# Attention scores of two query tiles on all four quarters of the array

## The diff under test

The score matmuls are issued in another order: tile w of group 0 for both heads, then tile w of group 1 for both heads. In group 1 head 0 writes its scores to partitions 64 to 127 and head 1 to partitions 0 to 63, so the four matmuls in a row use four different quarters. The value product reads the transposed probabilities of group 1 from the exchanged columns. The numbers and shapes of all instructions stay, and so do the waits.

```diff
+        def half_of(r, g):
+
+            return QT * (r if g == 0 else 1 - r)
+
...
-                for j in range(h * 2 * GROUP, (h + 1) * 2 * GROUP):
-                    g, w = j % (2 * GROUP) // GROUP, j % GROUP
-                    for r in range(2):
-                        last = pe.matmul(scores(h, g)[D * r:D * r + QT, w * COLS:(w + 1) * COLS],
-                                         qs[s][D * r:D * r + D, j * QT:(j + 1) * QT],
-                                         ks[s][D * r:D * r + D, j * COLS:(j + 1) * COLS], start=True, stop=True)
+                for w in range(GROUP):
+                    for g in range(2):
+                        j = (2 * h + g) * GROUP + w
+                        for r in range(2):
+                            q0 = half_of(r, g)
+                            last = pe.matmul(scores(h, g)[q0:q0 + QT, w * COLS:(w + 1) * COLS],
+                                             qs[s][D * r:D * r + D, j * QT:(j + 1) * QT],
+                                             ks[s][D * r:D * r + D, j * COLS:(j + 1) * COLS],
+                                             start=True, stop=True)
...
-                            q0 = w % GROUP * P + r * QT
+                            q0 = w % GROUP * P + half_of(r, w // GROUP)
                             last = pe.matmul(pv(h)[QT * c:QT * c + QT, t, r, :],
                                              pt[h][w // GROUP][0:COLS, q0:q0 + QT],
```

## The computation

```python
k_sum = k.reshape(B, H, nb, block, D).max(axis=3)
v_sum = v.reshape(B, H, nb, block, D).mean(axis=3)
scores_l = scale * np.matmul(q, k.transpose(0, 1, 3, 2))
mask_l = np.abs(pos[:, None] - pos[None, :]) < window
scores_s = scale * np.einsum('bhsd,bhnd->bhsn', q, k_sum)
scores_s = scores_s + np.log(block)
scores_l_m = np.where(mask_l, scores_l, -1000000000.0)
scores_all = np.concatenate([scores_l_m, scores_s], axis=-1)
scores_all = scores_all - np.max(scores_all, axis=-1, keepdims=True)
a = np.exp(scores_all)
a = a / (np.sum(a, axis=-1, keepdims=True) + 1e-09)
v_all = np.concatenate([v, v_sum], axis=2)
return np.matmul(a, v_all).astype(np.float32)
```

## Baseline

| | before |
|---|---|
| median of 3 runs | 400.47 us (400.45 to 401.61) |
| profiled execution, device time | 399.14 us |
| span of its trace | 397.4 us |
| mean granted TensorE clock | 0.996 |
| PE / PEld busy over the span | 95% / 89% |
| DVE / ACT / POOL busy over the span | 48% / 35% / 52% |
| L907 matmuls | 384 records, 275 ns mean |

### Profiler output for the unedited kernel

One profiled execution on the slowest core, in us unless ns is written; L12 is line 12 of the kernel. 1 busy time (PEld: TensorE's weight loads), 2 busy tenths in 40 slices (PEclk: granted clock), 3 DMA queues, 4 the chain that ended last, 5 costly groups with the idle time before them and its releaser, 6 DMA issues.

```text
span 397.4 us, 7240 instructions
## 1 busy us (share of the span) xinstructions
PE 379.2 (95%) x2654; PEld 354.7 (89%) x2654; DVE 188.9 (48%) x469; ACT 138.6 (35%) x280; POOL 205.0 (52%) x170
## 2 busy tenths in 40 slices
PE   7688898988899999999999999999999999999996
PEld 4577787876699999999999999999888999999996
DVE  3658987799954411222113555310237646234222
ACT  1577888487980110311011123322236501111000
POOL 4778762398987760645334767751008287332000
PEclk9899999999999999999999999999999999999999
DMA  8979944334102310011000133241000010001222
GB/s 277 331 217 294 272 125 107 87 87 115 40 2 79 108 26 0 2 53 54 0 0 2 53 82 85 59 119 53 2 0 0 2 36 19 0 0 40 90 89 99
DMA packets 13882, 30.83 MB, mean 78 GB/s; under 512 B 1696, under 2 KB 5024, under 8 KB 13856
## 3 DMA queue, kind: packets, MB, share of 16 engines
q1 hardware_dynamic: 13856, 30.48, 25.5%
HBM read 27.33 MB, written 3.15 MB: 77 GB/s over the span
## 4 chain that ended last, share of the span: by engine, by line
PE 84%; DVE 7%; POOL 4%; DMA 2%; issue 2%; SPq 1%; ACT 0%; DVEq 0%; POOLq 0%
PE ps L890 75%; PE ps L907 4%; PE ps L942 2%; DMA vt<-v_t 2%; PE ps L923 2%; POOL vs L456 1%; POOL vtree L436 1%; DVE turns L786 1%; DVE wrh L659 1%; DVE xth L731 1%; DVE xtl L733 1%; DVE zr L799 1%; SPq L329 1%; DVE ang L790 1%; PE ps L981 1%
## 5 line engine op out<-in xcount | busy, mean ns | idle before, releaser
L810 DVE TENSOR_TENSOR resid<-resid,ps 128x384 f32<-128x384 f32 x32 | 17.7, 552 | 60.5 <-PE ps L890 60.5
L524 POOL TENSOR_TENSOR vnl<-vraw,vnh x12 | 16.9, 1440 | 36.7 <-ACT vnh L646 36.7
L544 ACT ACTIVATE probs<-probs,negmax 128x120 f32<-128x120 f32 x96 | 29.8, 389 | 10.0 <-DVE negmax L699 10.0
L890 PE MATMUL ps<-wsh,vnl 128*128 128x384 f32 (+1 forms) x96 | 32.1, 335 | 0.0
L890 PE MATMUL ps<-wrh,zl 128*128 128x384 f32 (+1 forms) x96 | 32.1, 335 | 0.0
L890 PE MATMUL ps<-wrh,zh 128*128 128x384 f32 (+1 forms) x96 | 32.1, 335 | 0.0
L890 PE MATMUL ps<-wsh,vnh 128*128 128x384 f32 (+1 forms) x96 | 32.1, 335 | 0.0
L890 PE MATMUL ps<-wil,zh 128*128 x96 | 32.1, 335 | 0.0
L890 PE MATMUL ps<-wsl,vnh 128*128 128x384 f32 (+1 forms) x96 | 32.1, 334 | 0.0
L890 PE MATMUL ps<-wrl,zh 128*128 128x384 f32 (+1 forms) x96 | 32.1, 334 | 0.0
L890 PE MATMUL ps<-wih,zh 128*128 x96 | 32.1, 334 | 0.0
(11 more groups left out here) (118 smaller groups left out, 1064.2 us busy)
## 6 DMA issues: line engine op xcount, KB each, us to landing
vs<-v_win SPq DMA_DIRECT2D x8, 585.0 KB, 6.2
kt<-k_t SPq DMA_DIRECT2D x8, 400.0 KB, 5.3
qs<-q_t SPq DMA_DIRECT2D x8, 384.0 KB, 5.4
vt<-v_t SPq DMA_DIRECT2D x8, 384.0 KB, 6.7
out<-resid SPq DMA_DIRECT2D x16, 192.0 KB, 1.9
raw<-w_tokr SPq DMA_DIRECT2D x8, 288.0 KB, 2.8
raw<-w_toki SPq DMA_DIRECT2D x6, 384.0 KB, 3.0
raw<-w_sg SPq DMA_DIRECT2D x8, 288.0 KB, 2.8
```

Of the source, the lines that this page charges most:

```text
L524: pool.tensor_tensor(rows(vnl[b], j, DM), rows(vraw[b], j, DM), rows(vnh[b], j, DM).bitcast(F32), ALU.subtract).then_inc(vnl_done, 1)
L544: last = act.activation(p, p, ACT.Exp, bias=negmax[s][:, j:j + 1], scale=-1.0)
L810: dve.tensor_tensor(resid_tile(k, c), resid_tile(k, c), ps[:, 4 + k, 0:CH], ALU.add).then_inc(mix_used, 1)
L890: last = pe.matmul(dst, a, b, start=n == 0, stop=n == len(every) - 1)
```

## On the chip

Run time stayed within half a per cent, down by 0.48%.

| | before | after |
|---|---|---|
| median of 20 runs, taken together | 400.98 us | 400.27 us |
| range of the 20 runs | 399.24 to 403.69 us | 395.96 to 404.56 us |
| profiled execution, device time | 399.14 us | 402.99 us |
| span of its trace | 397.4 us | 401.2 us |
| mean granted TensorE clock in the trace | 0.996 | 0.979 |

The ratio of after to before is 0.9952, with an interval of 0.993 to 0.9973: about 1.9 us faster. It leaves out the most disturbed runs, which is why it shows more than the two medians.

The account below looks back on a forecast made before the run. A loop through TensorE, ScalarE and GpSimd, no engine full, was taken to set 13.5 us per two pairs. Two batches save 1.06 us, 0.9 after VectorE's limit; three cycles give 2.8: 400.47 - 2.8 = 397.7 us, range 396.4 to 399.9.

Parts of the forecast that it names:

- The four quarters work at once: Attention loop, score matmuls: the same 24 records of a batch can run on four quarters instead of two.
- The strongest way to the other side: Score batches: quarters sharing rows or columns exclude each other; 400.5 to 401.5 us; chances within 0.3% 0.15, slower 0.05.
- A batch falls from 1.38 to 0.85 us, the rate of the value products: Attention loop: value products' 24 records in 0.85 us taken as small matmuls' rate; each score batch 0.53 us shorter.
- The loop contains two batches for each two pairs, which gives 1.06 us, and VectorE takes some of it: 0.9 us: Attention loop: both batches on the path, 2 x 0.53 us saved; VectorE's limit leaves 0.9 us per cycle.
- the forecast that it becomes the limit: Attention loop: VectorE, with 1.28 us of room per two pairs, becomes the limit just beyond the 1.06 us gain.
- Three cycles give 2.8 us: Attention loop, about 22 to 62 us: three cycles at 0.9 us each, stated as 2.8 us off the total.
- What follows only starts earlier: After the loop: VectorE and GpSimd work until 109 us, then TensorE alone; both only start earlier.

Follow-up runs that it names:

- a second set of runs: The changed kernel once more with no edit, against the kernel before: median 400.04 us of 12 runs, ratio 0.997 (0.9943 to 0.9997).

## Review

### Why the prediction was right, and where its size came from

The prediction said 2.8 us faster; 1.9 us were measured (ratio 0.9952, interval 0.993 to 0.9973), and 1.2 us in a second set of runs (0.997, interval 0.9943 to 0.9997). **The main cause of the gain** is that a batch of score matmuls takes 0.84 instead of 1.45 us on the timeline, because it fills four quarters of the array and not two, and that this batch stood on the loop of the attention. Where no load interferes, two pairs of heads take 12.60 us instead of 13.54: that was measured with three quarters of the value windows left out of the loads of both kernels, and the changed kernel was then 2.6 us faster (0.9926 / 0.999). **What is missing of it** is lost mostly to late loads: with all of them, single cycles of the changed kernel take 13.7 to 15.4 us, with loads of the value channels of 8.1 to 9.85 us on the chain of waits. Lighter loads made the changed kernel 2.5 us faster (400.04 to 397.56 us; the intervals of the two ratios just touch) and left the old one where it was (ratio 0.999). Both kept traces of the changed kernel with all loads are of executions slower than its median, that of the kernel before is of one faster than its own, and four pairs take 28.0 and 28.6 us in the former against 27.1 us in the latter; the gain with all loads rests on the times of many runs.

Point by point:

- *The four quarters work at once.* Right. The strongest way to the other side, that quarters sharing rows or columns exclude each other, is refuted: 20 records run in a stretch of 0.2 us where 10 did. The Trainium skill, "TensorEngine Tiling (Array Packing)", section "Key Properties", says that "Different tiles can execute LdWeights and Matmul in parallel"; the trace agrees, with 0.84 us for 24 records on four quarters against 1.45 us on two.
- *A batch falls from 1.38 to 0.85 us, the rate of the value products.* Slightly too careful: measured in the same way as the 1.38 us, by its share of the chain, it is 0.78 us (read in the run with added matmuls, where the value products keep 0.85 us). The starts of the records of one quarter lie 0.102 us apart in both kernels, and neighbours on other quarters start 0.007 us later. So the rate of the value products is no floor for how fast small matmuls follow each other; a batch is shorter because each quarter has 6 records to do and not 12.
- *The loop contains two batches for each two pairs, which gives 1.06 us, and VectorE takes some of it: 0.9 us.* The size is right, nearly to the digit: 13.54 - 12.60 = 0.94 us. How it comes about is only half shown. With lighter loads the chain of the kernel before has two batches in a cycle (1.45 and 1.38 us). That of the changed kernel has one (0.84 us); the second and the value products ahead of it have left the chain, and ScalarE's copies and exponentials stand there instead. VectorE is busy for 12.44 of 12.60 us, which fits the forecast that it becomes the limit, but it doesn't stand on that chain. Which of the two sets the 12.60 us was not tested; that the 0.16 us allowed for the limit came so near the 0.12 us found is in part luck.
- *Three cycles give 2.8 us.* Three times 0.9 is 2.7. Close for light loads (2.6 us), too much for the real ones. The term that the sum lacked is the loads. A pair brings 1881 KB of 1024 bytes, or 1.93 MB (the 1.88 MB of the expectations took a KB as 1000 bytes). At 6.77 us for a pair that is 285 GB/s, at 6.30 us it is 306 GB/s, and the cycle of the changed kernel whose chain ran free of loads, 12.59 us, shows 299 GB/s and a DMA share of 1.00. The profile of before had the signs: a DMA share of 0.99 in the first of its two stretches, and a load of the value channels that landed 7.9 us after its issue (42.12 us), 0.1 us before its use (50.14 us). That load is queued only when the previous pair's key maxima have been spread, and in the changed kernel it came late. Queuing it about 2 us earlier gave 0.9929 (0.9898 to 0.996) with the same bytes, and the additions that need it waited no more, though two other loads then came late for the last pair. The intervals of this and of the changed kernel overlap, so the trace shows this step more firmly than the times do.
- *What follows only starts earlier.* Right: from the start of the last score batch to the end of the span it is 338.8 us before, and 338.3 us in the second trace of the changed kernel; the shorter batch itself is in this difference.

Three further costs are seen and not settled. The first is the clock. In 32 runs of the changed kernel the granted clock is 0.984 on average, in 23 of the kernel before 0.989, and the single times go with it: of 32 runs of the changed kernel the 10 at 0.987 average 398.9 us, the 4 at 0.979 average 402.6 us. In the 23 runs of the kernel before, the 12 at 0.987 average 401.1 us and the 11 at 0.991 average 400.7 us. In the second trace of the changed kernel TensorE waits 0.78 us for a load and 2.00 us for the key maxima, then the clock falls from its upper level of 2.4 to 1.2 GHz, and the next transposes and value products take longer (timeline):

```profile
53.97 0.92 PE L949 MATMUL ps<-vs,pt 120*64 120x65 f32 x24 [0.78 <-DMA vs<-v_win]
56.89 0.91 PE L913 MATMUL ps<-ks,qs 64*64 64x120 f32 x24 [2.00 <-POOL ks L450]
57.91 1.48 PE L930 MATMUL ps<-ident,probs 128*120 128x128 f32 x6
59.32 1.57 PE L949 MATMUL ps<-vs,pt 120*64 120x65 f32 x24
```

They take 1.48 and 1.57 us instead of 0.82 and 0.92 us, 1.3 us together, on the path. This low stretch follows a late load; with lighter loads, or with the value channels queued earlier, the traced clock stays at 1.00 from 25 us on. That the clock is a consequence of the late loads there is therefore plausible, but it isn't shown: with the heads exchanged and the old order of issue a load took 9.24 us on the chain, TensorE waited up to 1.92 us, and the clock stayed at 1.00 from 25 us on as well. And the run that filled TensorE's idle time with idle matmuls (ratio 0.9941, clock up to 0.996) changed the spacing of the loads as well, so the share of the clock alone stays open.

The second lies ahead of the loop. In every trace a low stretch of the clock stands between 10 and 27 us: about 3 us long in the trace of before, 7 us in that of the kernel before with lighter loads, and from 3 us (added matmuls) to 14 us (the first trace) in those of the changed kernel. The load of the value channels that opens the chain there (issued at 4.5 us) takes 7.8 us in the trace of before and 8.6 to 10.0 us in the seven others, and the first score batch of the loop starts at 22.1 and 22.6 us in the two traces of the old kernel and at 22.7 to 24.1 us in the six of the changed one. Most of what parts the mean clocks of the traces lies here, and up to 2 us of time. Whether the change has a part in it was not tested.

The third is VectorE's copy of the key windows: 0.75 and 1.68 us in a cycle of before, 1.89 us on average in a cycle of the changed kernel that took 13.68 us, 1.43 us with light loads. It was long where GpSimd was copying at the same time; no run was made to isolate that.

### What to carry to other kernels

Before a faster stage is priced, work out what its loads then need: bytes per step over the new time of the step, against the GB/s and DMA share of the same stretch, and for each single load the time from issue to landing against the time from issue to use; the median of several hides the tight one (6.9 us here, where the tight one took 7.9 of 8.0 us). A load that lands 0.1 us ahead of its use is a limit in waiting, and one that is queued behind a late semaphore makes the loop depend on its latency. With small matmuls, let neighbours in the stream use different quarters: four quarters gave 0.84 us where two gave 1.45 us.

### What the runs showed of the hardware

- Matmuls of 64x64 on different quarters of the array start 0.007 us apart, and each quarter keeps its own pace of 0.102 us for a record of 120 columns after the first one or two, whether one or three other quarters are at work (traces of before and after, score batches at 58.60 and 54.27 us).
- Matmuls for an idle quarter start before earlier ones in the stream that wait for a busy quarter: with the exchange alone the second diagonal began 0.27 us into the batch, when only three of the six records of each quarter of the first diagonal had started (read from the two series of starts; the records don't name their quarter). The batch took 1.10 us where the same order without the exchange took 1.45 us.
- The latency of a load scatters, and was longer with more bytes queued beside it: for the same 384 KB, medians in the loop of 6.9 us (before), 7.4 and 8.5 us (two traces of after) and 4.7 us (light loads), with single ones from 3.9 to 9.9 us in one trace. The times of the changed kernel scatter more too, 395.96 to 404.56 us in 20 runs where the kernel before had 399.24 to 403.69 us; that this comes from the loads isn't shown.
- The GB/s alone don't say that the queues are full: 299 GB/s in the loop stood beside a DMA share of 1.00, and 391 GB/s ahead of it, from 12 to 14 us in the trace of before, beside 1.03.
